# Attention and two MLPs on one core: 64-row masks, a 97th column, and an earlier first block

**Profile.** The page is one execution under the profiler, slowest core; times in us unless marked ns, Lnnn a source line. Parts: engine busy times, 40 slices in busy tenths (PEclk is TensorE's granted clock), DMA queues, the critical chain, the costliest instruction groups (busy, mean ns, idle before and its releaser), DMA issues.

```text
span 1059.1 us, 16736 instructions
## 1 busy us (share of the span) xinstructions
PE 1043.5 (99%) x6148; PEld 863.0 (81%) x6148; DVE 794.3 (75%) x1169; ACT 598.2 (56%) x985; POOL 196.8 (19%) x196
## 2 busy tenths in 40 slices
PE   7999998999999999999999999999999999999998
PEld 6878877888888888888888888888888888888887
DVE  4159988989989988998998998986664655736660
ACT  4357777877877877877787787832123111411111
POOL 3603332221122121312321202200012001200000
PEclk9999999999999999999999999999999999999999
DMA  9979976111111411231141040154552346423412
GB/s 289 251 170 232 245 206 217 60 44 47 74 55 45 134 62 57 60 114 64 52 141 45 35 184 1 55 194 189 201 206 100 139 145 240 159 103 139 147 63 80
DMA packets 132270, 133.52 MB, mean 126 GB/s; under 512 B 91516, under 2 KB 111996, under 8 KB 126844
## 3 DMA queue, kind: packets, MB, share of 16 engines
q1 hardware_dynamic: 130492, 129.72, 37.8%
q10 hardware_dynamic: 1728, 3.15, 0.8%
HBM read 98.24 MB, written 34.60 MB: 125 GB/s over the span
## 4 chain that ended last, share of the span: by engine, by line
PE 96%; ACT 1%; issue 1%; DVE 1%; DMA 1%; ACTq 0%; SPq 0%; DVEq 0%
PE banks L1612 25%; PE banks L262 24%; PE banks L1672 22%; PE banks L1708 6%; PE banks L1690 6%; PE banks L772 4%; PE banks L791 3%; PE banks L832 2%; PE banks L819 2%; PE banks L810 2%; PE banks L761 1%; PE banks L803 1%; DMA w_raw<-in_moe_w 1%; ACT xt_sb L578 0%; ACT pT L562 0%
## 5 line engine op out<-in xcount | busy, mean ns | idle before, releaser
L262 PE MATMUL banks<-x_hi,weights 128*128 128x512 f32 x768 | 251.8, 390 | 0.0
L1612 PE MATMUL banks<-g_hi,weights 128*128 128x512 f32 x768 | 251.1, 389 | 0.0
L1672 PE MATMUL banks<-weights,ring 128*128 128x512 f32 x1008 | 232.2, 389 | 0.0
L1672 PEld LDWEIGHTS banks<-weights,ring 128*128 128x128 f32 x1008 | 189.3, 188 | 39.2
L1612 PEld LDWEIGHTS banks<-g_hi,weights 128*128 128x128 f32 x768 | 144.2, 188 | 30.0
L262 PEld LDWEIGHTS banks<-x_hi,weights 128*128 128x128 f32 x768 | 144.3, 188 | 29.8
L262 PE MATMUL banks<-x_lo,weights 128*128 128x512 f32 x384 | 149.5, 389 | 0.0
L1612 PE MATMUL banks<-g_lo,weights 128*128 128x512 f32 x384 | 149.5, 389 | 0.0
L1537 DVE TENSOR_TENSOR a<-a,banks 128x512 f32<-128x512 f32 x84 | 57.7, 687 | 63.2 <-PE banks L1672 62.4
L1460 DVE SCALAR_TENSOR_TENSOR sq<-sq,bcoef,habs 128x512 f32<-128x512 f32 x96 | 77.2, 804 | 36.0 <-ACT sq L1274 35.4
L1537 DVE TENSOR_TENSOR b<-b,banks 128x512 f32<-128x512 f32 x84 | 57.5, 685 | 61.8 <-PE banks L1672 61.8
(11 more groups left out here) (119 smaller groups left out, 1585.9 us busy)
## 6 DMA issues: line engine op xcount, KB each, us to landing
ring<-second_mlp_products_dram SPq DMA_DIRECT2D x24, 1792.0 KB, 7.2
v_sb<-in_v SPq DMA_DIRECT2D x44, 160.0 KB
qk_sb<-in_q SPq DMA_DIRECT2D x24, 256.0 KB, 3.7
x_transposed_dram<-y_sb SPq DMA_DIRECT2D x6, 1024.0 KB, 7.1
x_raw<-x_transposed_dram SPq DMA_DIRECT2D x5, 1024.0 KB, 6.4
w_raw<-in_moe_w SPq DMA_DIRECT2D x8, 512.0 KB, 5.3
raw_w<-in_moe_w_in SPq DMA_DIRECT2D x16, 256.0 KB, 3.3
raw_w<-in_moe_w_out SPq DMA_DIRECT2D x16, 256.0 KB, 3.2
```

Of the source, the lines that this page charges most:

```text
L262: last = nc.tensor.matmul(to[:, :], slot[:, m, a, cols], x[:, c, :], start=c == 0 and n == 0, stop=c == KC - 1 and n == 2)
L1612: last = nc.tensor.matmul(bank[4 + c][:, :], slot[:, m, a, cols], g[:, m % G_BUFS, :], start=m == 0 and n == 0, stop=m == SLOTS - 1 and n ...
L1672: last = nc.tensor.matmul(to[:, :], w[:, c, a, RING_OF[n], :], x[:, c, :], start=c == 0 and i == 0, stop=c == 1 and i == 2)
```

**Old kernel.**

| | before |
|---|---|
| median of 3 runs (lowest, highest) | 1060.68 us (1059.91, 1064.69) |
| the profiled execution's own time | 1060.89 us |
| span of the profiled execution | 1059.1 us |
| mean granted TensorE clock | 0.998 |
| TensorE busy | 1043.5 us, 99% |
| VectorE busy | 794.3 us, 75% |
| ScalarE busy | 598.2 us, 56% |
| GpSimd busy | 196.8 us, 19% |

**Task.**

```python
# attention: B, H, S, D = 4, 8, 768, 64; chunks of 32 queries, 16 keys left, 8 right, 8 memory keys
for c in range(nc):
    k_full = np.concatenate([mem_k, k_ctx], axis=2)
    scores = scale * np.matmul(q_c, k_full.transpose(0, 1, 3, 2))
    scores = scores - np.max(scores, axis=-1, keepdims=True)
    a = np.exp(scores)
    a = a / (np.sum(a, axis=-1, keepdims=True) + 1e-09)
    out[:, :, c_start:c_end] = np.matmul(a, v_full)
# first MLP, 3072 tokens, 512 -> 2048 -> 512
h = x @ w_in
P = a[0] + a[1] * h + a[2] * h2 + a[3] * h3
Q = 1.0 + np.abs(b[0]) * np.abs(h) + np.abs(b[1]) * h2
x = (P / (Q + 1e-06)) @ w_out
# second MLP, 512 -> 1024 -> 1024 -> 512
out = (((x @ w1) * (x @ w2)) @ w3) @ w_out
```

**Change tried.** Each of a tile's two mask products contracts 64 rows instead of 128 and takes the mask of an inner tile; in the first and the last tile of a batch two short products over the outer columns (16 or 8 of each head pair) are added for the missing neighbours. The probabilities get a 97th column that holds 1e-9 and enters the sum, so the operation that added it is gone. ScalarE makes the four chunks of x_hi in tiles 15 to 18 (before: two each in tiles 18 and 19), VectorE and GpSimd make x_lo after tiles 18 and 19 (before: 19 and 20 on VectorE, 19 and 21 on GpSimd). The hidden products of slots 0 to 3 now stand in tiles 20 to 23, and ScalarE's and VectorE's orders at the seam follow.

```diff
@@ -82,7 +82,8 @@
 LN2 = 0.6931471805599453
 Q_ONE = 1.0 + 1e-6
 SM_EPS = 1e-9
-X_LO_AT = (19, 21)
+X_HI_AT = (15, 16, 17, 18)
+X_LO_AT = (18, 19)
 
 UNITS = JS
 PRODUCTS = 7
@@ -148,7 +149,7 @@
 
     def __call__(self, name, shape, dtype=F32):
         t = self.nc.alloc_sbuf_tensor_at(name, shape, dtype, offset=self.at)
-        n = 4
+        n = 2 if dtype == BF16 else 4
         for s in shape[1:]:
             n *= s
         self.at += (n + 31) // 32 * 32
@@ -298,8 +299,8 @@
     x12 = nc.alloc_sbuf_tensor_at("x12", [P, KEPT - AHEAD, KC, P], F32, offset=base + KEPT_SLOT * 4 * BLK * 4)
     memk_sb = pT[0:B * MEM, 0:KC, :].rearrange("p a c -> p (a c)")
 
-    probs_at = (work + LINE - 1) // LINE * LINE + (G_BUFS + 1) * BLK * 4
-    qk_at = probs_at + (G_BUFS - 1) * BLK * 4
+    qk_at = (work + LINE - 1) // LINE * LINE + 2 * G_BUFS * BLK * 4
+    probs_at = qk_at - 2 * H * (KEYS + 1) * 4
     small, at, low = Place(nc, sh.small.at, sh.small.end), Place(nc, qk_at, sh.raw_at - 2 * BLK * 4), \
         Place(nc, work, probs_at)
     ident = small("ident", [P, P])
@@ -309,9 +310,10 @@
     rsums = small("rsums", [P, H])
     qT = at("qT", [P, 2, PAIRS, HALF])
     kT = [low("kT0", [P, PAIRS, WINDOWS, KEYS]), at("kT1", [P, PAIRS, WINDOWS, KEYS])]
-    probs = Place(nc, probs_at, qk_at)("probs", [P, 2, H, KEYS])
+    probs = Place(nc, probs_at, qk_at)("probs", [P, 2, H, KEYS + 1])
     memkT = low("memkT", [P, PAIRS, B * MEM])
-    mask = low("mask", [P, 3, KEYS], BF16)
+    mask = low("mask", [P, 1, KEYS], BF16)
+    edges = low("edges", [P, 2, P], BF16)
     chunks = at("chunks", [P, P], BF16)
     xt_sb = Place(nc, sh.raw_at - 2 * BLK * 4, sh.raw_at)("xt_sb", [P, 2, KC, P])
 
@@ -328,7 +330,7 @@
     v_loaded = [sem(f"v_loaded{u}") for u in range(V_BUFS)]
     turned, turned_copied, mem_placed = sem("turned"), sem("turned_copied"), sem("mem_placed")
     scored, maxed, centred, exped = sem("scored"), sem("maxed"), sem("centred"), sem("exped")
-    summed, sum_eps, rsum_ready, normalised = sem("summed"), sem("sum_eps"), sem("rsum_ready"), sem("normalised")
+    summed, eps_placed, rsum_ready, normalised = sem("summed"), sem("eps_placed"), sem("rsum_ready"), sem("normalised")
     p_transposed, pT_ready = sem("p_transposed"), sem("pT_ready")
     pv_done, xt_ready = sem("pv_done"), sem("xt_ready")
 
@@ -495,7 +497,7 @@
 
         def x_lo_odd(c):
 
-            pool.wait_ge(turned, 1 + TURNED * 2 * B)
+            pool.wait_ge(turned, 1 + TURNED * (2 * B - 1) + PAIRS)
             pool.wait_ge(x_hi_ready, c + 1)
             pool.tensor_tensor(out=in_tiles(x_lo[:, c, :]), in0=x0[:, :, c, :], in1=in_tiles(f32(x_hi[:, c, :])),
                                op=ALU.subtract).then_inc(sh.x_lo_pool, 1)
@@ -553,7 +555,7 @@
 
         def exp(b, pos):
             act.wait_ge(centred, TPB * b + pos + 1)
-            p = probs[:, pos % 2, :, :].rearrange("p h c -> p (h c)")
+            p = probs[:, pos % 2, :, 0:KEYS]
             nc.scalar.activation(p, p, ACT.Exp, scale=float(D) ** -0.5).then_inc(exped, 1)
 
         def copy_pT(b, pos):
@@ -604,10 +606,9 @@
         for n in range(*FOLD_TURNS[JS]):
             copy_turned(0, n // TURNED, n % TURNED)
 
-        def x_his(cs):
-
-            for c in cs:
-                nc.scalar.activation(in_tiles(x_hi[:, c, :]), x0[:, :, c, :], ACT.Copy).then_inc(x_hi_ready, 1)
+        def x_hi_chunk(c):
+
+            nc.scalar.activation(in_tiles(x_hi[:, c, :]), x0[:, :, c, :], ACT.Copy).then_inc(x_hi_ready, 1)
 
         def tile_step(b, pos, last=False, keep=False):
             copy_pT(b, pos)
@@ -625,36 +626,36 @@
                     copy_turned(b + 1, pos // 3, c)
             if not keep:
                 store_x(b, pos)
-            if last and pos == 0:
+            if TPB * b + pos in X_HI_AT:
                 act.wait_ge(xt_ready, 1 + AHEAD)
                 act.wait_ge(turned, 1 + TURNED * (2 * B - 1))
-            if last and pos < 2:
-                x_his(range(2 * pos, 2 * pos + 2))
+                x_hi_chunk(X_HI_AT.index(TPB * b + pos))
 
         for b in range(B - 1):
             for pos in range(TPB):
                 tile_step(b, pos, keep=TPB * b + pos < KEPT)
-        for pos in range(TPB - 2):
+        for pos in range(TPB - 3):
             tile_step(B - 1, pos, last=True)
-        tail.copy_pT, tail.copy_xT, tail.store_x = copy_pT, copy_xT, store_x
+        tail.copy_pT, tail.copy_xT, tail.store_x, tail.exp = copy_pT, copy_xT, store_x, exp
 
     @block.vector
     def _(dve):
 
         nc.vector.memset(qk_sb[0:LEFT, 0, 1, 0:DM], 0.0).then_inc(k_zeroed, 1)
         nc.vector.memset(qk_sb[P // 2:P, 1, 1, (K_GROUPS - 1) * DM:K_GROUPS * DM], 0.0).then_inc(k_zeroed, 1)
-        nc.vector.memset(chunks[:, :], 0.0).then_inc(masks_ready, 1)
+        nc.vector.memset(probs[:, :, :, KEYS:KEYS + 1], SM_EPS).then_inc(eps_placed, 1)
+        nc.vector.memset(chunks[:, :], 0.0)
+        nc.vector.memset(edges[:, :, :], 0.0).then_inc(masks_ready, 1)
         nc.vector.memset(mask[:, :, 0:CTX], MASKED)
         nc.vector.memset(mask[:, :, CTX:KEYS], 0.0).then_inc(masks_ready, 1)
         dve.wait_ge(masks_ready, 2)
-        for c in range(P // CHUNK):
-            rows = slice(c * CHUNK, (c + 1) * CHUNK)
-            nc.vector.memset(chunks[rows, rows], 1.0)
-            at = c * CHUNK % WIN
-            for pos in range(3):
-                lo = at + (LEFT if pos == 0 and c == 0 else 0)
-                hi = at + LEFT + CHUNK + (0 if pos == 2 and c == P // CHUNK - 1 else RIGHT)
-                last = nc.vector.memset(mask[rows, pos, lo:hi], 0.0)
+        nc.vector.memset(edges[:, 0, 0:CHUNK], 1.0)
+        nc.vector.memset(edges[:, 1, P - CHUNK:P], 1.0)
+        for n in range(P // CHUNK):
+            rows, at = slice(n * CHUNK, (n + 1) * CHUNK), n * CHUNK % WIN
+            for q in range(at, P, WIN):
+                nc.vector.memset(chunks[rows, q:q + CHUNK], 1.0)
+            last = nc.vector.memset(mask[rows, 0, at:at + LEFT + CHUNK + RIGHT], 0.0)
         last.then_inc(masks_ready, 1)
 
         def w3_lo(i):
@@ -681,13 +682,14 @@
             dve.wait_ge(maxed, t + 1)
             if t >= 2:
                 dve.wait_ge(p_transposed, 2 * (t - 1))
-            nc.vector.tensor_tensor(out=probs[:, pos % 2, :, :].rearrange("p (a e) c -> p e a c", e=2),
+            nc.vector.tensor_tensor(out=probs[:, pos % 2, :, 0:KEYS].rearrange("p (a e) c -> p e a c", e=2),
                                     in0=score_bank(pos % 2),
                                     in1=neg_max[:, :].rearrange("p (e a) -> p e a", e=2).unsqueeze(3)
                                     .broadcast_to([P, 2, PAIRS, KEYS]), op=ALU.add).then_inc(centred, 1)
 
         def total(b, pos):
             dve.wait_ge(exped, TPB * b + pos + 1)
+            dve.wait_ge(eps_placed, 1)
             nc.vector.tensor_reduce(out=sums[:, :], in_=probs[:, pos % 2, :, :], axis=AX.X, op=ALU.add)\
                 .then_inc(summed, 1)
 
@@ -697,11 +699,9 @@
             dve.wait_ge(summed, t + 1)
             if t > 0:
                 dve.wait_ge(normalised, t)
-            nc.vector.tensor_scalar(rsums[:, :], sums[:, :], SM_EPS, None, ALU.add).then_inc(sum_eps, 1)
-            dve.wait_ge(sum_eps, t + 1)
-            nc.vector.reciprocal(rsums[:, :], rsums[:, :]).then_inc(rsum_ready, 1)
+            nc.vector.reciprocal(rsums[:, :], sums[:, :]).then_inc(rsum_ready, 1)
             dve.wait_ge(rsum_ready, t + 1)
-            nc.vector.tensor_tensor(out=probs[:, pos % 2, :, :], in0=probs[:, pos % 2, :, :],
+            nc.vector.tensor_tensor(out=probs[:, pos % 2, :, 0:KEYS], in0=probs[:, pos % 2, :, 0:KEYS],
                                     in1=rsums[:, :].unsqueeze(2).broadcast_to([P, H, KEYS]),
                                     op=ALU.mult).then_inc(normalised, 1)
 
@@ -740,15 +740,15 @@
 
         def x_los(c):
 
-            dve.wait_ge(turned, 1 + TURNED * 2 * B)
+            dve.wait_ge(turned, 1 + TURNED * (2 * B - 1) + PAIRS)
             dve.wait_ge(x_hi_ready, c + 1)
             nc.vector.tensor_tensor(out=in_tiles(x_lo[:, c, :]), in0=x0[:, :, c, :], in1=in_tiles(f32(x_hi[:, c, :])),
                                     op=ALU.subtract).then_inc(sh.x_lo_dve, 1)
 
         for t in range(1, TILES - 2):
             tile_step(t // TPB, t % TPB)
-            if t in (TILES - 5, TILES - 4):
-                x_los(2 * (t - TILES + 5))
+            if t in X_LO_AT:
+                x_los(2 * X_LO_AT.index(t))
             if t == TPB:
                 coefficients()
         tail.softmax, tail.p_transposed = tile_step, p_transposed
@@ -792,17 +792,26 @@
                                            qk_sb[0:n, f, w, g * DM + a * P:g * DM + (a + 1) * P], ident[0:n, 0:n])
             last.then_inc(turned, 1)
 
+        def score_rows(u, e):
+            return bank[2 * u + e][:, 0:PAIRS * KEYS].rearrange("p (a c) -> p a c", a=PAIRS)
+
         def scores(b, pos):
 
```

(34 more changed lines are left out.)

**Forecast.** The prediction took TensorE to bound the kernel nearly everywhere; 1060.7 less 1.8 for the masks and 3.4 for the last tiles gave 1055.5, taken as 1056.0 us, with 1053 to 1060 us in 8 of 10 cases.

**Outcome.** About level: a run takes 0.41% less time than it did.

| | before | after |
|---|---|---|
| median of 12 runs (lowest, highest) | 1061.0 us (1059.68, 1064.69) | 1057.53 us (1056.45, 1058.0) |
| ratio after / before, 95% interval | | 0.9959 (0.9952 to 0.9967) |
| the profiled execution's own time | 1060.89 us | 1057.31 us |
| span of the profiled execution | 1059.1 us | 1055.5 us |
| TensorE busy | 1043.5 us | 1040.7 us |

The kernel is 3.5 us faster, 0.41%; the forecast was 4.7 us. The runs of both were taken side by side.

What follows compares the result with a forecast made beforehand.

Steps and rivals of the forecast that it cites:

- TensorE is the limit nearly everywhere: Whole kernel: TensorE busy 49.74 of 50 us in 100 to 150 us, so only its own work or waits count.
- The masks of 64 rows save 0.13 us a tile: Mask products of each tile: two on different array halves overlap, 0.13 us less a tile, 3.1 us over 24 tiles.
- the edge products cost 0.16 us in 8 tiles: Added products in 8 of 24 tiles, two each with own weight load: estimated to give back 1.3 us.
- The 97th column only keeps VectorE from becoming the limit: Softmax sum: removes a 0.16 us VectorE operation a tile, not the loop's limit; helps the last tiles a little.
- 6.2 us of idling and low clock in the last tiles: TensorE from 155 us on: idling plus 1.3 us of slow clock; 3.4 us gained, about 2.8 us left.
- VectorE's wait for x_hi falls away: Last tiles: VectorE waits 2.0 us for x_hi, which making x_hi earlier removes.
- a first product fills tile 20: Last tiles: a first hidden product now gives TensorE work in tile 20, part of the 3.4 us gain.
- its way to end slower: Transfers or ScalarE hold the loop, masks give nothing, last-tile idling stays: 1063 us; slower by over 0.5% had chance 0.06.
- The transfers, at a share of 0.96, could hold the loop: Loop, 100 to 150 us: DMA, close behind TensorE, might limit so masks give nothing; part of the 1063 us case.

**Why the kernel became 3.5 us faster, and what of the prediction held.**

The main cause: in the kernel before, VectorE waited for x_hi between tiles 19 and 20, TensorE ran dry behind it and then worked at a lower clock. Making x_hi from tile 15 on removes this, and alone it gives most of the gain: with only x_hi and x_lo moved the kernel took 1057.80 us against 1062.02 before (ratio 0.9962, interval 0.9948 to 0.9976), where the whole change has 0.9959. In the profiles, the stretch from the transposes of attention tile 0 to the first output product of the first MLP becomes 2.53 us shorter by this alone and 3.59 us by the whole change; of the rest the shorter masks give 0.82, the 97th column and the earlier first products together 0.24. The chain, in the timeline of the kernel before (start, length, engine; [x <-y] is idle time and what ended it):

```profile
156.21 1.15 ACT L610 ACTIVATE x_hi<-x 128x512 fp32r<-128x512 f32 x2 [0.47 <-ACT xt_sb L578]
...
156.94 0.69 DVE L745 TENSOR_TENSOR x_lo<-x,x_hi 128x512 fp32r<-128x512 f32 x1 [1.96 <-ACT x_hi L610]
...
157.55 0.95 DVE L675 TENSOR_REDUCE neg_max<-banks 128x8 f32<-128x768 f32 x1
...
158.47 1.15 PE L832 MATMUL banks<-pT,v_sb 96*64 96x64 f32 x32 [1.20 <-ACT pT L562]
159.28 0.95 DVE L684 TENSOR_TENSOR probs<-banks,neg_max 128x768 f32<-128x768 f32 x1
...
160.26 0.84 ACT L557 ACTIVATE probs<-probs 128x768 f32<-128x768 f32 x1 [1.94 <-DVE probs L684]
...
160.58 0.96 DVE L704 TENSOR_TENSOR probs<-probs,rsums 128x768 f32<-128x768 f32 x1
...
161.59 1.94 PE L819 MATMUL banks<-ident,probs 128*96 128x128 f32 x8 [1.97 <-DVE probs L704]
...
165.19 1.15 PE L832 MATMUL banks<-pT,v_sb 96*64 96x64 f32 x32
```

VectorE's program has x_lo ahead of its next maximum (L675) and of the sums and the normalising of tile 20 (L704), so x_lo's delay reaches ScalarE's exponential and TensorE's transposes. The copy of pT, which ScalarE makes and TensorE waits for, is late too, since two x_hi stand ahead of it. The eight transposes then take 1.94 us instead of 1.08, and from them to the multiplication by v (L832) it is 3.60 us where the kernel with only x_hi and x_lo moved needs 2.15: the granted clock is 0.66 over 160 to 165 us, that is partly the lower of its two levels, 1.2 instead of 2.4 GHz, after TensorE had been idle for 1.2 and 1.97 us around one busy stretch of 1.15. The Trainium skill ("TensorE: Matmul & The Clock Gate", Part 1) says that the array's default is the gated half rate and that activity releases it; this trace agrees in that the fall follows the idling. With x_hi early no such fall is in the profile, and the mean granted clock was 0.999 or 1.000 in its five runs, where the kernel before had 0.995 to 0.998 in 14 of the 15 runs beside it. The fifteenth had 1.000 and took 1061.40 us, so the clock isn't all of the difference. Most of the others, at 0.997, lost more to the clock than the profiled execution, at 0.998; that may be why the medians show 4.2 us for this edit and the profiled executions 3.1.

Point by point:

- *TensorE is the limit nearly everywhere, so only its own work or waits count.* Right. In the changed kernel VectorE's extra operation put back cost 0.09 us over the 15 tiles of the loop.
- *The masks of 64 rows save 0.13 us a tile, the edge products cost 0.16 us in 8 tiles, net 1.8 us.* This step failed in size, in both terms, and the errors partly cancelled. From the first mask product to the scores a tile does save 0.15 us (0.42 to 0.27), but the mask product starts 0.50 instead of 0.41 us after the last turn, which leaves 0.06. The sum overlooked these 0.09 us. The likely reason, which no run isolates: both kernels switch between products over all rows and products over 64 rows; before, the switch stood behind the masks and was hidden in the 0.42, now it stands ahead of them. The edge products, put at 0.16 us, cost 0.01 us in a batch's last tile (scores start 0.28 us after the masks, not 0.27) and 0.03 in its first (0.30): they run beside each other while the mask products are still under way. With the old masks put back into the changed kernel the stretch took 110.08 us instead of 109.26, so the masks are worth 0.82 us there. Put alone into the kernel before they gave nothing that can be measured (ratio 1.0000, 0.9987 to 1.0013).

The two tiles side by side, the timeline of the kernel before:

```profile
82.43 0.57 PE L791 MATMUL banks<-ident,qk_sb 96*128 96x96 f32 x4
82.84 0.49 PE L803 MATMUL banks<-mask,chunks 128*128 128x384 bf16 x2
83.26 0.89 PE L810 MATMUL banks<-kT,qT 64*64 64x96 f32 x32
```

and of the kernel after, an edge tile:

```profile
81.55 0.57 PE L791 MATMUL banks<-ident,qk_sb 96*128 96x96 f32 x4
82.05 0.34 PE L805 MATMUL banks<-mask,chunks 64*128 64x384 bf16 x2
82.22 0.18 PE L812 MATMUL banks<-mask,edges 64*128 64x32 bf16 x2
82.33 0.89 PE L819 MATMUL banks<-kT,qT 64*64 64x96 f32 x32
```

The Trainium skill ("TensorEngine Tiling (Array Packing)", Key Properties) has that tiles load weights and multiply in parallel and that a change of the tiling mode drains the engine. The trace agrees with the first, as each mask product takes 0.33 us and the pair 0.34. It fits the second, as the added gap of 0.09 us stands where the mode now changes.

- *The 97th column only keeps VectorE from becoming the limit and helps the last tiles a little.* Right in kind: with the operation put back the stretch from tile 0 to the first output product was 0.89 us longer, nearly all of it from tile 19 on, though the medians don't separate the two.
- *Of 6.2 us of idling and low clock in the last tiles (1.3 of it for the clock) 3.4 us go: VectorE's wait for x_hi falls away, and a first product fills tile 20.* Right in mechanism; the clock's part measured 1.45 us. The sum was too high by 0.6 us. From tile 15 to the first output product the profiles shrink by 47.38 less 44.53, 2.85 us. Two costs were missed. The x_hi chunks in tiles 15 to 18 aren't free: 0.63 us each, ahead of the copy of pT, they stretch these tiles by 1.36 us; the prediction had this only as a part of its way to end slower. And the fourth hidden product had stood between the last multiplication by v and the first output product, where it hid ScalarE's copy of that result; moved ahead, it exposes a wait of 1.33 us. With this wait moved behind the first two column blocks the kernel took 1055.25 us against 1062.02 before (ratio 0.9936, 0.9919 to 0.9952), and the step became 1.24 us shorter.
- *The prediction took both parts of the last tiles as one gain.* How far they overlap stays open. By the medians x_hi early alone brought 4.2 us and the rest of the change with x_hi late 2.4 us (1059.84 against 1062.26), together more than the 3.5 of the whole change. In the profiles of the stretch they nearly add up: 2.53 and 1.35 against 3.59 us.
- *The transfers, at a share of 0.96, could hold the loop.* They didn't; their share rose to 1.00 in 100 to 150 us with no wait of TensorE for them there.

The range, 1053 to 1060 us, held the time; of the 5.2 us that the terms add up to, 3.5 came, about 1 us missing in the masks and 0.6 in the last tiles. What stays open: all five profiles of kernels with x_hi early, and that of the changed kernel with x_hi put back late, have 0.4 to 1.0 us more between the first output product and the end than the kernel before and the one with only the masks changed, in part a wait of 0.2 to 0.7 us for the second MLP's weights. No run isolates that.

**What to carry to other kernels.**

Where an engine alternates between kinds of work, measure a replacement from the end of the neighbour before to the start of the neighbour behind: a cost of switching moves with the new work and doesn't show between its own rows. Before moving filler work out of a slot, ask what it was hiding there, and split the wait that it exposes so that it stands ahead of the first work that needs it. And where idling also lowers the clock, the fix of the one stall that starts it is worth more than its length: here the clock gave back 1.45 us on top of the shorter waits.

**What the runs showed of the hardware.**

- Two mask products over 64 rows on different halves of the array take 0.34 us together and 0.33 us each; two over 128 rows took 0.49 together and 0.32 each. A 64-row product behind transposes over 96 or 128 rows starts 0.09 to 0.10 us later than a 128-row product in the same place.
- Two short products (64 rows) with a weight load of their own behind the masks moved the next work by 0.01 us with 32 columns and by 0.03 with 64.
- TensorE's clock fell to the lower level after two waits of 1.20 and 1.97 us around 1.15 us of work. At that level eight transposes took 1.94 us instead of 1.08, and two 64-row mask products 0.50 us instead of 0.34.
- A mean granted clock of 0.998 in one profiled execution didn't stand for the kernel: most of its other runs had 0.997. With only the masks shortened, the profile shows a second fall (0.66 over 165 to 170 us, where the kernel before had 1.00) and a stretch 1.89 us longer although 19 tiles of it had become 0.76 us shorter, and yet its median was that of the kernel before.
